# Decay weights asked for a round sooner, own terms one step ahead, less filler, and ScalarE's table loaded at once, in an attention kernel with two feed-forward layers

### What does this kernel compute?

```python
for t in range(S):                      # r, k, v, w: (2, 8, 768, 48)
    kt, vt, rt, wt = (k[:, :, t], v[:, :, t], r[:, :, t], w[:, :, t])
    cur = np.einsum('bhd,bhe->bhde', u[None] * kt, vt)
    y[:, :, t] = np.einsum('bhd,bhde->bhe', rt, state + cur)
    state = wt[:, :, :, None] * state + np.einsum('bhd,bhe->bhde', kt, vt)
# x = y with the heads side by side: (2, 768, 384)
xn = (x - mu) / np.sqrt(var + 1e-06) * g_ln
x = x + np.maximum(xn @ w_ch1, 0.0) @ w_ch2            # 384 -> 1536 -> 384
h = np.maximum(x @ w_in, 0.0)                           # 384 -> 1024
u, v = (h[..., :512], h[..., 512:])
v_s = np.einsum('ts,bsd->btd', w_spatial, normalised(v)) + b_spatial[None, :, None]
out = (u * v_s) @ w_out                                 # 512 -> 384
```

### What was edited?

The decay weights of a tile are asked for three steps ahead instead of two, and ahead of k and r in the queue. The own term of tile s + 1 is computed and picked at the end of step s (j = 3) and no longer at the head of step s + 1. VectorE makes the decays in other slots (two in one slot at times), puts `h1_lo` ahead of them, `next_state` ahead of `h1_lo`, and decays the state two slots earlier. ScalarE copies the level-64 block ahead of the near scores. N_KEEP is 3, not 5. ScalarE's first operation is now a tiny one on `half`, which GpSimd writes first, so its table is loaded before the inputs are there.

```diff
-N_KEEP = 5
+N_KEEP = 3
...
             for k, s, j in slots_of_scan():
+                if j == 0 and 4 <= s + 3 < NT:
+                    load_w(s + 3)
                 if j == 0 and 4 <= s + 2 < NT:
-                    load_w(s + 2)
                     load_k(s + 2)
                     load_r(s + 2)
...
                 level_done(pool, i, n)
+                if i == n == 0:
+                    pool.wait_ge(uk_ready, 1)
...
+            gp.memset(half[:, :], -0.5).then_inc(half_set, 1)
             gp.memset(near[0][:, :, :], 0.0).then_inc(near_zeroed, 1)
...
-            gp.memset(half[:, :], -0.5)
...
@@ -628,10 +633,6 @@
                 act.wait_ge(middle_placed, N_MIDDLE * (i + 1))
                 act.wait_ge(low_placed, N_LOW * (i + 1))
                 act.wait_ge(own_placed, i + 1)
-                if i:
-                    act.wait_ge(y_done, i)
-                else:
-                    act.wait_ge(score_zeroed, 1)
                 for s0 in range(0, P, Q):
                     last = sc.copy(score[s0:s0 + Q, :, s0:s0 + Q], near[i % 2][s0:s0 + Q, :, :])
                 last.then_inc(near_placed, 1)
@@ -642,6 +643,10 @@
                 act.wait_ge(high_done, N_HIGH * i + n - N_LOW + 1)
                 if i >= ALONE and i + 1 < NT:
                     act.wait_ge(low_placed, N_LOW * (i + 1) + n - N_LOW + 1)
+                if i:
+                    act.wait_ge(y_done, i)
+                else:
+                    act.wait_ge(score_zeroed, 1)
                 for s0 in range(0, P, 2 * c):
                     last = sc.copy(score[s0:s0 + c, :, s0 + c:s0 + 2 * c], upper_bank(i, n)[s0:s0 + c, :, :])
                 last.then_inc(blocks_placed, 1)
...
+            act.wait_ge(half_set, 1)
+            sc.activation(first_use[:, :], half[:, :], ACT.Identity, scale=half[:, 0:1])
             own_k(0)
...
                 if j == 2 and s >= 1:
+                    place_blocks(s - 1, 6)
                     place_near(s - 1)
-                    place_blocks(s - 1, 6)
                     if s >= 2 and carries(s - 2):
...
                 level_done(dve, i, n)
+                if i == n == 0:
+                    dve.wait_ge(own_done, 1)
...
                 if i >= 2:
                     dve.wait_ge(near_placed, i - 1)
                 dve.wait_ge(own_done, i + 1)
-                dve.wait_ge(low_done, N_LOW * i + 1)
-                if i > ALONE:
-                    level_done(dve, i - 1, N_LOW)
                 mk = msk[:, N_MASKED * Q // 2:]
                 ve.copy_predicated(near[i % 2][:, :, :], mk[:, None, :].to_broadcast([P, H, Q]),
                                    low[:, :, Q:2 * Q]).then_inc(own_placed, 1)
...
+                if n == N_LOW - 1 and i + 1 < NT:
+                    dve.wait_ge(own_done, i + 2)
...
-                at_slot = N_LOW * s + j
-                for i in range(4, NT, 2):
-                    n = at_slot - (N_LOW * (i - 2) + 3)
-                    if 0 <= n < NL:
-                        return [(i, n)]
-                return []
+                if s % 2:
+                    return [(s + 1, n) for n in {2: (1, 2), 3: (3,)}.get(j, ())] if 3 <= s < NT - 1 else []
+                early = [(s, n) for n in {2: (4, 5), 3: (6,)}.get(j, ())] if 4 <= s < NT else []
+                return early + ([(s + 2, 0)] if j == 3 and s + 2 < NT else [])
...
@@ -961,32 +967,34 @@
                     r_right(s, j)
                 if s > ALONE and j < N_HIGH:
                     r_right(s - 1, N_LOW + j)
-                if j == 0 and s < NT:
-                    own_select(s)
+                if k == 0:
+                    own_select(0)
                 if s < NT:
                     select(s, j)
+                if j == 3 and s + 1 < NT:
+                    own_select(s + 1)
                 if 1 <= s <= ALONE and j < N_HIGH:
                     r_right(s - 1, N_LOW + j)
                 if j < N_MIDDLE and s >= 1:
                     select(s - 1, N_LOW + j)
-                for i, n in decay_plan(s, j):
-                    decays(i, n)
+                if j == 1 and s >= 2 and carries(s - 2):
+                    next_state(s - 2)
+                n = f1_of(k)
+                if n is not None:
+                    h1_lo(n)
+                for i, m in decay_plan(s, j):
+                    decays(i, m)
                 if j == 0 and s >= 2:
                     for part in range(3):
                         x_stats(s - 2, part)
-                    if carries(s - 2) and not first(s - 2):
-                        decay_state(s - 2)
                 if j == 1 and s >= 2:
-                    if carries(s - 2):
-                        next_state(s - 2)
                     norm(s - 2)
+                if j == 2 and s >= 2 and carries(s - 1) and not first(s - 1):
+                    decay_state(s - 1)
                 if j == 3 and s >= 2:
                     turned_lo(s - 2, "XT", (s - 2) // TG, (s - 2) % TG)
-                n = f1_of(k)
-                if n is not None:
-                    h1_lo(n)
-                    if n and n % NF == 0:
-                        add_f2(n // NF - 1)
+                if n and n % NF == 0:
+                    add_f2(n // NF - 1)
             for part in range(3):
                 x_stats(NT - 1, part)
...
                 te.wait_ge(uk_ready, i + 1)
-                if i:
-                    te.wait_ge(low_placed, N_LOW * i)
-                if i > ALONE:
-                    te.wait_ge(blocks_placed, i - 1)
                 for a in range(NPR):
                     for s0 in range(0, P, Q):
                         for e, (lo, hi) in enumerate(HALF):
@@ -1074,10 +1078,16 @@
                 if n:
                     r_ready(te, i, n - 1)
                     k_ready(te, i, n - 1)
+                else:
+                    k_loaded(te, i)
+                    r_loaded(te, i)
+                if n == 0 and i:
+                    te.wait_ge(low_placed, N_LOW * i)
+                    te.wait_ge(own_placed, i + 1)
+                if n == 1 and i == 0:
+                    te.wait_ge(own_placed, 1)
                 if 1 <= n < N_LOW:
                     te.wait_ge(low_placed, N_LOW * i + n)
-                    if n == 1:
-                        te.wait_ge(own_placed, i + 1)
                     if i > ALONE and n <= N_MIDDLE:
                         te.wait_ge(middle_placed, N_MIDDLE * (i - 1) + n)
                     elif i > ALONE:
...
             for k, s, j in slots_of_scan():
                 if s < NT:
-                    if j == 0:
-                        own_term(s)
                     near_level(s, j)
+                    if k == 0:
+                        own_term(0)
+                    if j == 3 and s + 1 < NT:
+                        own_term(s + 1)
                 if s >= 1 and j < N_MIDDLE:
```

### Where does the old version spend its time?

How to read it: one execution, slowest core, us unless ns; L and a number is a source line. 1 busy time by engine, 2 the same in 40 slices (tenths; PEclk the granted TensorE clock), 3 DMA queues, 4 the chain that set the end, 5 groups by cost and what they waited for, 6 DMA issues and landing times.

```text
span 451.3 us, 12778 instructions
## 1 busy us (share of the span) xinstructions
PE 419.4 (93%) x5460; PEld 391.2 (87%) x5460; DVE 219.9 (49%) x492; ACT 148.1 (33%) x327; POOL 124.6 (28%) x149
## 2 busy tenths in 40 slices
PE   2998498889989999999999989999999999999997
PEld 2888388878989999999999988999998988999897
DVE  1777266673837576665744344324127754412120
ACT  3234232434334242324234341222225732111112
POOL 3656237343553432422322232001003410000000
PEclk9999769989999999999999999999999999999999
DMA  7823314322331311000000020000042200010102
GB/s 206 250 66 98 87 40 123 87 77 61 100 108 54 108 44 48 20 20 3 3 3 1 2 71 0 1 1 0 0 134 76 71 0 1 0 55 0 54 17 87
DMA packets 26556, 24.62 MB, mean 55 GB/s; under 512 B 1666, under 2 KB 23426, under 8 KB 26500
## 3 DMA queue, kind: packets, MB, share of 16 engines
q1 hardware_dynamic: 26500, 23.80, 17.8%
HBM read 21.44 MB, written 2.36 MB: 53 GB/s over the span
## 4 chain that ended last, share of the span: by engine, by line
PE 80%; DVE 8%; issue 7%; POOL 2%; ACT 1%; DMA 1%; SPq 0%; DVEq 0%; POOLq 0%; ACTq 0%
PE bank L1178 12%; PE bank L1180 10%; PE bank L1179 10%; PE low_bank L1097 6%; PE low_bank L1178 6%; PE low_bank L1180 5%; PE low_bank L1179 5%; PE high_bank L1178 3%; PE high_bank L1180 3%; PE high_bank L1179 3%; PE bank L1222 3%; PE bank L1145 2%; PE low_bank L1067 2%; PE bank L1172 2%; DVE near L843 2%
## 5 line engine op out<-in xcount | busy, mean ns | idle before, releaser
L539 POOL TENSOR_TENSOR kin<-kin,wtot 128x256 f32<-128x256 f32 x60 | 46.5, 782 | 58.4 <-PE low_bank L1097 56.5
L1097 PEld LDWEIGHTS low_bank<-rin,kin 64*64 64x64 f32 x2048 | 36.9, 140 | 15.0 <-issue 10.8
L1097 PE MATMUL low_bank<-rin,kin 64*64 64x32 f32 x2048 | 41.5, 225 | 8.9 <-DVE near L843 4.3
L800 DVE TENSOR_TENSOR rin<-rin,wtot 128x256 f32<-128x256 f32 x60 | 35.7, 603 | 27.5 <-PE low_bank L1097 27.1
L549 POOL TENSOR_TENSOR ffw<-stage,ffw 128x384 fp32r<-128x384 f32 (+1 forms) x26 | 29.2, 1123 | 44.0 <-ACT ffw L622 43.9
L843 DVE COPY_PREDICATED near<-msk,low_bank 128x256 f32<-128x256 int32 x64 | 32.7, 555 | 0.4
L1222 PE MATMUL bank<-idt 128*128 128x128 f32 x200 | 31.0, 308 | 0.0
L931 DVE SCALAR_TENSOR_TENSOR h10l<-bank,h10h 128x384 fp32r<-128x384 f32 x24 | 13.3, 555 | 31.0 <-ACT h10h L678 31.0
L1222 PEld LDWEIGHTS bank<-idt 128*128 128x128 f32 x200 | 26.9, 212 | 1.0
L556 POOL TENSOR_TENSOR vrstd<-vmv,half 128x1 f32<-128x1 f32 x12 | 7.7, 642 | 70.8 <-DVE vmv L1016 70.8
L1178 PE MATMUL bank<-xnT0h,ffw 128*128 128x384 f32 x66 | 24.8, 376 | 2.0 <-DVE h10l L931 1.8
(11 more groups left out here) (241 smaller groups left out, 1155.3 us busy)
## 6 DMA issues: line engine op xcount, KB each, us to landing
stage<-in_w SPq DMA_DIRECT2D x12, 384.0 KB, 3.4
kin<-in_kT SPq DMA_DIRECT2D x12, 256.0 KB, 3.9
rin<-in_rT SPq DMA_DIRECT2D x12, 256.0 KB, 4.3
win<-in_wT SPq DMA_DIRECT2D x12, 256.0 KB, 3.7
vin<-in_v SPq DMA_DIRECT2D x12, 192.0 KB, 4.0
out<-ob SPq DMA_DIRECT2D x12, 192.0 KB, 1.9
stage<-in_w_in SPq DMA_DIRECT2D x4, 384.0 KB, 3.3
x<-in_w_sp SPq DMA_DIRECT2D x4, 384.0 KB, 4.5
```

The lines of the kernel that those rows point to most:

```text
L539: last = gp.tensor_tensor(k, k, wr[:, :, :, None].to_broadcast([P, NPR, m, c]), ALU.mult)
L800: last = ve.tensor_tensor(r, r, wl[:, :, :, None].to_broadcast([P, NPR, m, c]), ALU.mult)
L1097: mm = te.matmul(dst[s0:s0 + Q, NPR * e + a, :], kin[i % 4][lo:hi, a, s0:s0 + Q], r[:, :, 1, :], start=True, stop=True)
```

### What were the times without the change?

| | before |
|---|---|
| time, median of 3 runs | 454.48 us (454.09 to 456.05) |
| the profiled execution | 453.11 us, its span 451.3 us |
| TensorE matmul busy | 419.4 us (93%) |
| VectorE / ScalarE / GpSimd busy | 219.9 / 148.1 / 124.6 us |
| TensorE busy in 0:12, 12:20, 20:35, 35:75 us | 4.06, 7.45, 13.57, 30.16 us |
| TensorE busy in 75:120, 120:165, 165:210 us | 40.38, 43.14, 44.96 us |
| keep_going (L1222), whole run | 200 records, 31.0 us busy |
| the same, share of the chain that ends at 125 us | 11.1% |
| VectorE busy in 35:40 and 75:80 us | 4.90 us each |
| own select (L815), each on the chain up to 125 us | 0.75 to 0.78 us |

### What was predicted before the run?

Up to slot 20 a chain through TensorE, VectorE and GpSimd bounds the kernel, then nearly always busy TensorE. Terms of 11.5, 1.3, 4, 1.5 and 0.5 sum to 18.8 us off, less 1.5 for clock: about 437 us, range 429 to 445.

### Faster or slower?

New time over old: 0.9845, so faster.

The kernel takes 447.27 us (median of 4 runs, 446.74 to 450.02) where the kernel before took 454.28 in the same comparison. The ratio is 0.9845, with an interval of 0.981 to 0.9881: faster by about 1.5%, 7.0 us. The forecast was 437 us.

The account below looks back on a forecast made before the run.

Parts of the forecast that it names:

- main term: Slot 11, decays of tiles 4 and 5: earlier weight request removes the stall and TensorE's low clock; 11.5 us off.
- the reordering on ScalarE was free: ScalarE's copies of level-64 block and near scores: the prediction gives no term or size for their order.
- h1's low part ahead would bring 0.5 us: Later in the kernel, h1's low parts made ahead of the decays: 0.5 us off.
- TensorE's work after slot 20 as unchanged: After slot 20 (about 88 us): TensorE busy nearly throughout, its work there left as it is by the change.
- 4 us for less filler: Twenty slots: keep-going work falls 10.5 us, somewhat under half on the path; 4 us taken off.
- the 1.5 us for the clock: Added back for short stretches of low clock that fewer keep-going matmuls may bring: 1.5 us.
- The table load: Kernel start: the 1.28 us load moves under the first DMAs, all on the chain; 1.3 us off.
- The strongest way against: First 90 us: 40% less filler drops TensorE's clock to 0.5 repeatedly; about 20 us back, 457 us; no separate chance given.
- the own terms: Head of each step: making own terms a step ahead removes the 0.8 us own select; 1.5 us off in all.

### Why was the prediction right in its main term and wrong in its time?

The change made the kernel 1.5% faster, 454.28 to 447.27 us; the forecast was 437, with 445 as the upper end. The direction was right, the size was not.

**What made it faster: the early request, and its term was right.** The forecast took 11.5 us for the stall at slot 11, where VectorE waited 6.96 us for weights that were asked for at 47.34 us behind a weight chunk, and TensorE then ran at half clock. The kernel before with this one edit takes 442.58 us, 11.7 less than 454.28 and 12.4 less than the 454.95 beside which it ran. The decay starts at 43.97 us and no longer at 50.88. That is the main cause of the measured gain, and more than the whole of it: the other parts together cost 4.7 us.

**First step that failed: that the reordering on ScalarE was free.** The forecast did not price it at all. The changed kernel copies the block of level 64 first and the near scores, those of the low and middle levels, behind it (two copies, 1.24 us). The near copies need only the low and middle levels, and can run while ScalarE has nothing to do; the level-64 block comes last from TensorE. So they now stand in a chain that ends in TensorE's wait: level-64 product, level-64 copy 0.58, near copies 1.24, state's copy 0.71, ScalarE's half of the weights 0.51, GpSimd's half 0.99, GpSimd's scaling of k 0.66, low level 3. TensorE's idle before that level was 2.06 us in the kernel before (slot 15), then 0.99, 1.00 and 0.27; it became 3.64, 2.33, 2.15 and 1.59. Behind the 3.64 the granted clock was 0.56 in 55 to 60 us and 0.76 in 60 to 65, a mean between the two levels of 1.2 and 2.4 GHz; behind the 2.33 it was 0.81 and 0.85 in 90 to 100 us. With the near copies put ahead again, and all else of the change kept, the kernel takes 441.04 us: 6.2 less. The four waits are 4.2 us shorter then, and the clock is 1.00 in 90 to 100 us.

A copy on ScalarE can hold up GpSimd's scaling of k here because GpSimd took its work in the order of the program: it stood idle 3.44 us, up to 55.05, before its half of the weights, while the product that k's scaling waits for (low level 2) had ended on TensorE at 51.45 us, and VectorE had scaled r by the same decays at 52.04. The Trainium skill, "PSUM — Partial Sum Buffer", section "Engine vs sequencer instructions", says that the queues of ScalarE, VectorE and GpSimd are strict FIFO; these waits agree with it.

**Second step that failed: that h1's low part ahead would bring 0.5 us.** The small wait of TensorE for it did go (2.0 us in 90 to 250 us, in four waits). But in a step's last slot VectorE now waits for h1 (1.52 us at 186.97) before it makes the low part of the turned tile (0.86 us), and TensorE turns k into the same PSUM bank only when that has been read. Six waits, 4.0 us, came in 90 to 250 us. With h1's low part put behind again the kernel takes 443.6 us, 3.7 less. The forecast took TensorE's work after slot 20 as unchanged, because it was busy there nearly throughout; between slots 31 and 48 the change lost 3.8 us. That an engine is always busy says that little can be gained beside it; it does not say that nothing can be lost, since a new wait in front of it costs time there.

**Third step that failed: 4 us for less filler.** The filler of a slot went from ten records, that is five matmuls (1.31 us at full clock), to six records (0.86). The forecast took 4 us for that and 1.5 off again for a clock that falls, because the chain of waits of the kernel before had 11.1% of its first 125 us on filler. With five filler matmuls a slot again the changed kernel takes 446.87 us against 447.27; with both orders put back too, 436.57 against 436.18 with three. So three in place of five are worth nothing, to 0.4 us in the steadier pair. The traces show small effects that cancel. From the filler of slot 0 to that of slot 4 the kernels with five matmuls take 11.5 and 11.7 us and those with three 12.4 to 13.4, since the clock was full sooner with five. From slot 4 to slot 8 those with three take 11.4 to 11.9 us, against 12.3 with five where the clock stayed full; so of 1.8 us less filler 0.5 to 0.9 are won. From slot 8 to slot 11, at full clock, it is 11.14 us in all four traces with three and 11.14 and 11.29 with five: 1.4 us of filler less, and next to nothing won. From slot 8 to slot 20 it is 45.5 to 47.1 us with three, 46.5 and 47.2 with five, for 5.4 us less. So the 1.5 us for the clock was about right, and what was mis-sized is the 4 us for the filler, of which about 1 is seen. A chain that is followed back through a busy engine counts whatever ran there last, also what only fills the time until the next release. What sets the pace in its place is not shown by a run of its own. VectorE's busy time in 28 to 44 us, 11.66 us of 16 before and 13.34 after, points to VectorE.

**The table load: right in kind, smaller.** The forecast took 1.3 us for ScalarE's table being loaded while the first inputs are still on their way. The load moved from 5.22 us to 0.73, and the scaling of k by u began at 5.66 and no longer at 6.52: 0.86 us, since it then waited for its input, which in this run landed at 5.57 us. It was not run alone. The Trainium skill, "ScalarE: Activation LUTs", section "What ACT_TABLE_LOAD costs", gives about 1283 ns for the load itself; this trace has 1.28 us.

**The strongest way against, a clock that falls again and again, came only in small part.** The forecast feared 20 us from it in the first 90 us. The granted clock over the whole run was 0.989 after and 0.981 before. The changed kernel has two low stretches, 55 to 65 and 90 to 100 us, each behind a wait before low level 3. Besides, its filler ran at half speed up to 18.16 us, where that of the kernel before ran at full speed from 13.19 on: its filler of slot 0 started 1.66 us earlier than before (8.14 against 9.80 us), that of slot 4 0.98 us later (21.57 against 20.59).

**The sum.** With both orders put back and all the rest kept the kernel takes 436.18 us, close to the forecast 437, but not for the forecast reasons: the request brings 11.7 to 12.4 us, and the rest (own terms ahead, decays and state decay in other slots, the table) 6.4 us (442.58 to 436.18), of which 2.0 before slot 20 and 3.4 in slots 20 to 31. The forecast had 5.8 us for everything beside the stall (1.3, 4, 1.5 and 0.5, less the 1.5 for the clock), of which 1.5 for the own terms. Two of these terms failed, as told above, so it is luck that the sums agree so well. Which of these parts brings the 6.4 was not tried; the filler is not one of them, as its net is nothing.

### What carries over to other kernels?

When operations of an in-order engine are reordered, ask of each which input comes last: one whose inputs are long there belongs ahead of one that waits for the slowest engine, or its length is added to the chain behind (1.24 us of copies made four waits of TensorE 4.2 us longer together, and the kernel 6.2 us slower, with a lower clock behind two of the waits). A bundle of changes with a positive sum can hide parts that take back more than half of what the others gain, so each part wants a run of its own: here one edit was 4.7 us better than the bundle, and the bundle less two reorderings was 11.1 us better. Filler that a followed-back chain shows on the busiest engine is no gain until it is shown that nothing else sets the pace there.

### What did the runs show of the hardware that I had not expected?

Idle stretches of TensorE of nearly the same length were followed by a low clock in one execution and by a full one in another. Behind 2.33 us idle, up to 92.21 us, the changed kernel had a granted clock of 0.81 and 0.85 in 90 to 100 us; with five filler matmuls a slot, 2.32 us idle at the same place (up to 93.48) were followed by 1.00. With the early request alone 2.42 us idle (up to 58.75) left it at 1.00 in 55 to 65 us; with both orders back and five fillers 2.28 us (up to 55.35) were followed by 0.67 in 55 to 60. And 1.22 us idle in the run with the early request alone (up to 84.42) were followed by 0.70 in 85 to 90. So the length of one idle stretch does not tell what it costs; what decides is not shown here.

At the very start the row of the granted clock does not tell the speed. In 12 to 20 us it says 1.00 for the changed kernel, while a slot's filler (three matmuls, six records) still took 1.65 us, against 0.94 later (timeline):

```profile
13.94 1.65 PE L1232 MATMUL bank<-idt 128*128 128x128 f32 x6
...
18.16 1.65 PE L1232 MATMUL bank<-idt 128*128 128x128 f32 x6
...
21.57 0.94 PE L1232 MATMUL bank<-idt 128*128 128x128 f32 x6
```

Filler was run at full speed for the first time from 11.18 and 13.79 us on in the changed kernel's two runs with five matmuls a slot, from 13.19 and 13.31 in the kernel before and that kernel with the early request alone (five as well), and from 16.89, 20.82, 21.34 and 21.57 us in the four runs with three. So with more filler the clock came up sooner at the start, and the kernel's time shows nothing of it, since the filler itself costs about as much. The 16.89 and the 20.82 are of kernels that do the same up to slot 20, one with h1's low part ahead, one with it last: the moment moves by 4 us from one execution to another, and slot 20 came at 77.51 and 78.77 us.
